# Attention, mixture of experts and gated layer on one core: two chunks of two batches become four of one

## The edit

Four chunks of one batch (576 tokens, 36 windows) take the place of the two halves. A chunk's routing, experts and gated layer run beside the next chunk's 36 windows, and only the fourth chunk's run after the last window. Expert tiles have 64 rows; the first tile of each of the 8 experts always runs, with its weights loaded in halves of 1 MB into a ring of five buffers, and an expert with more than 64 tokens in a chunk gets late tiles. The second expert product is done as two 256-column products on the two column halves of TensorE. The gated layer has 24 units of 288 tokens to a chunk. Its weights are split in high and low parts once, beside the first chunk's attention, and those of the gate and value products are stored to DRAM and loaded for each chunk; the split down weights stay on the chip. A chunk's down projection comes in ten half tiles, each in a window of the next chunk's period (windows 3 to 19).

```diff
-HALVES = 2
-TOK = B * S // HALVES
-NT = TOK // P
-MID = NT // 2
-BODY = 2 * NT
-ITS = H // 2
-KC = (S + P - 1) // P
-KL = S - (KC - 1) * P
+CH = B
+TOK = S
+NT = (TOK + P - 1) // P
+LAST = TOK - (NT - 1) * P
+KC = NT
+HP = H // 2
+VT = 2 * TOK // P
+MID = VT // 2
+WIN = HP * VT
+N = CH * WIN
 DC = DM // P
 EC = FE // P
 FC = FF // P
 HFC = FC // 2
-WP = 3
-WC = FC // WP
-XS = 96
-XT = TOK // XS
-MT = XT + NE
+XS = 64
+XT = TOK // XS - 1
+MT = NE + XT
 SLOTS = MT * XS
-TB = 3
-NB = TOK // TB
+NB = TOK // 2
+UNITS = 2 * FC
+KD = 2 * NT
...
-SB = 6
+SB = 5
+PREP = FC + FC // 2
+RING = 5
+HW = DC * FE // 2
 NEG = -3.0e38
 SCALE = float(D) ** -0.5

-
-C_ID, C_UP, C_ONE = 0, P, 2 * P
-C_THR = 3 * P
+W_ROUTE, W_RANKS, W_SCATTER, W_TURN, W_EXP = 1, 2, 3, 5, 6
+W_LATE = W_EXP + 2 * NE
+W_ADD, W_X, W_GATE = W_LATE + 1, W_LATE + 2, W_LATE + 3
+DOWN_AT = (3, 4, 5, 7, 9, 11, 13, 15, 17, 19)
+HI_AT = (1, 2) + DOWN_AT[:-2]
+
...
+            def split_store(s):
+                par = s % 2
+                sp.wait_ge(split_lo, s + 1)
+                sp.dma_start(whd[s], wh[par][:, :, :, :].rearrange("p a b c -> p (a b c)").bitcast(F32)).then_inc(split_out[par], 16)
+                sp.dma_start(wld[s], wl[par][:, :, :, :].rearrange("p a b c -> p (a b c)").bitcast(F32)).then_inc(split_out[par], 16)
+
...
+            def used(q, k):
+
+                sp.wait_ge(q["e_h" if k % 4 < 2 else "e_y"], k // 4 * 2 + k % 2 + 1)
+
+            def expert_w(m, k):
+                q, j, r = sems[m], k // 4, k % 2
+                if k >= RING:
+                    used(q, k - RING)
+                src = first_half(w1e[j], r) if k % 4 < 2 else second_half(w2e[j], r)
+                sp.dma_start(half(k % RING), src).then_inc(q["e_w"][k % RING], 16)
+
...
+            def hidden(m, j, par, r, weights):
+                q = sems[m]
+                if r == 0:
                     pe.wait_ge(q["e_Tc"], j + 1)
-                wait(pe, q["e_hc"], 2 * j + s - 1)
-                for m in range(EC // 2):
-                    f = (s * (EC // 2) + m) * P
+                    wait(pe, q["e_hc"], j)
+                for i in range(EC // 2):
+                    f = r * (EC // 2) + i
                     for c in range(DC):
                         for g in range(2):
-                            last = nc.tensor.matmul((pB, pA)[s][64 * g:64 * g + 64, m * XS:(m + 1) * XS], first_weights(q)[par][:, c, f + 64 * g:f + 64 * g + 64],
-                                                    xTe[par][:, c, :], start=c == 0, stop=c == DC - 1)
+                            last = nc.tensor.matmul(pA[64 * g:64 * g + 64, f * XS:(f + 1) * XS], weights[:, c, i * P + 64 * g:i * P + 64 * g + 64], xTe[par][:, c, :],
+                                                    start=c == 0, stop=c == DC - 1)
                 last.then_inc(q["e_h"], 1)

-            def from_hidden(q, j, jj, par, s):
-                if s == 0:
-                    pe.wait_ge(q["e_w2"][par], jj * 16 + 16)
+            def from_hidden(m, j, r, weights):
+                q = sems[m]
+                if r == 0:
                     wait(pe, q["e_yc"], j)
-                pe.wait_ge(q["e_hc"], 2 * j + s + 1)
-                for m in range(EC // 2):
-                    f = s * (EC // 2) + m
-                    last = nc.tensor.matmul(pC[0:XS, :], hT[s][:, m, :], second_weights(q)[par][:, f, :], start=f == 0, stop=f == EC - 1)
-                if s:
-                    last.then_inc(q["e_y"], 1)
+                    pe.wait_ge(q["e_hc"], j + 1)
+                for i in range(EC // 2):
+                    f = r * (EC // 2) + i
+                    for g in range(2):
+                        last = nc.tensor.matmul(pC[64 * g:64 * g + 64, 0:DM // 2], hT[:, f, :], weights[:, i, g * (DM // 2):(g + 1) * (DM // 2)],
+                                                start=f == 0, stop=f == EC - 1)
+                last.then_inc(q["e_y"], 1)
+
...
+            def unit(m, u):
+                n, fc, par = UNITS * m + u, u // 2, u // 2 % 2
+                if u == 0:
+                    pe.wait_ge(xl_ready, NT * (m + 1))
+                    wait(pe, o_copied, NT * m)
+                if u % 2 == 0:
+                    pe.wait_ge(w_in[par], (FC // 2 * m + fc // 2 + 1) * 32)
+                tok = slice(u % 2 * NB, u % 2 * NB + NB)
+                for g, (bank, left, done) in enumerate((((pA, pC)[u % 2], g_used, g_ready), ((pB, pD)[u % 2], a_ready, v_ready))):
+                    wait(pe, left, n - 1)
                     for c in range(DC):
                         nc.tensor.matmul(bank[:, 0:NB], wh[par][:, g, c, :], xh[:, c, tok], start=c == 0, stop=False)
                         nc.tensor.matmul(bank[:, 0:NB], wh[par][:, g, c, :], xl[:, c, tok], start=False, stop=False)
                         last = nc.tensor.matmul(bank[:, 0:NB], wl[par][:, g, c, :], xh[:, c, tok], start=False, stop=c == DC - 1)
-                    last.then_inc(q[done], 1)
-
-            def down(q, t, par, first=False):
-
-                wait(pe, q["o_copied"], t - 1)
-                for s in range(2):
-                    pe.wait_ge(q["a_lo"], 2 * t + s + 1)
-                    for m in range(HFC):
-                        fc = s * HFC + m
-                        if first:
-                            pe.wait_ge(q["wo_lo"], fc // WC + 1)
-                        nc.tensor.matmul((pA, pB)[par][:, :], ah[s][:, m, :], woh[:, fc, :], start=fc == 0, stop=False)
-                        nc.tensor.matmul((pA, pB)[par][:, :], ah[s][:, m, :], wol[:, fc, :], start=False, stop=False)
-                        last = nc.tensor.matmul((pA, pB)[par][:, :], al[s][:, m, :], woh[:, fc, :], start=False, stop=fc == FC - 1)
-                    last.then_inc(q["o_ready"], 1)
-
+                    last.then_inc(done, 1)
+
+            def down(m, k):
+                n, t, s = KD * m + k, k // 2, k % 2
+                if s == 0:
+                    wait(pe, o_copied, NT * m + t)
+                if k == 0:
+                    pe.wait_ge(a_ready, UNITS * (m + 1))
+                pe.wait_ge(a_lo, n + 1)
+                for f in range(HFC):
+                    fc = s * HFC + f
+                    o, hi, lo = pD[0:rows(t), :], ah[s][:, f, 0:rows(t)], al[s][:, f, 0:rows(t)]
+                    nc.tensor.matmul(o, hi, woh[:, fc, :], start=fc == 0, stop=False)
+                    nc.tensor.matmul(o, hi, wol[:, fc, :], start=False, stop=False)
+                    last = nc.tensor.matmul(o, lo, woh[:, fc, :], start=False, stop=fc == FC - 1)
+                last.then_inc(o_ready, 1)
+
+            def beside(c, w):
+                m = c - 1
+                if w == 0 and m:
+                    unit(m - 1, UNITS - 2)
+                    unit(m - 1, UNITS - 1)
+                if w == W_ROUTE:
+                    router_tiles(m)
+                if W_EXP <= w < W_LATE:
+                    j, second = (w - W_EXP) // 2, (w - W_EXP) % 2
+                    if second:
+                        expert_second(m, j)
+                        if j + 1 < NE:
+                            turn_tokens(m, j + 1, (j + 1) // 2, (j + 1) % 2)
+                    else:
+                        expert_first(m, j)
+                if w == W_X:
+                    for t in range(3):
+                        turn_x(m, t)
+                if m and down_part(w) is not None:
+                    down(m - 1, down_part(w))
+                if w == W_LATE:
+                    late_experts(m)
+                if w >= W_GATE:
+                    unit(m, 2 * (w - W_GATE))
+                    unit(m, 2 * (w - W_GATE) + 1)
+
...
+            def after(c, w):
+                m = c - 1
+                if w == W_RANKS:
+                    ranks(m)
+                if w == W_TURN:
+                    turn_tokens(m, 0, 0, 0)
+                if w == W_X:
+                    for t in range(3, NT):
+                        turn_x(m, t)

             pe.wait_ge(const_ok, 2)
+            pe.wait_ge(pads_zeroed, 3)
+            for n in range(4):
+                scores(n)
+            for c in range(CH + 1):
+                for w in range(WIN):
+                    n = c * WIN + w
+                    if n + 4 < N:
+                        scores(n + 4)
+                    if n < N:
+                        turn_probs(n)
+                    if c:
+                        beside(c, w)
+                    if n < N:
+                        attend(n)
+                    if c:
+                        after(c, w)
+            unit(CH - 1, UNITS - 2)
+            unit(CH - 1, UNITS - 1)
+            for k in range(KD):
+                down(CH - 1, k)
```

More of the change, by code:

```diff
@@ L59, in wait, with rows, build @@
         eng.wait_ge(sem, n)
-def before(n):
-    return 0 if isinstance(n, int) and n < 2 else n - 1
-def build(nc, qx, kx, vx, w9, w1, w2, wg, wv, wo, cst, out):
+def rows(t):
+    return LAST if t == NT - 1 else P
+def build(nc, qx, kx, vx, w9, w1, w2, wg, wv, wo, cst, tri, out):
```

(292 more changed lines are left out.)

1016 lines of the change are left out of this document (372 added, 644 removed).

## What the kernel has to compute

```python
def _attn_ref(q, k, v):
    scores = scale * np.matmul(q, k.transpose(0, 1, 3, 2))
    kth = np.partition(scores, -32, axis=-1)[..., -32:-31]
    scores = np.where(scores >= kth, scores, -1000000000.0)
    scores = scores - np.max(scores, axis=-1, keepdims=True)
    attn = np.exp(scores)
    attn = attn / (np.sum(attn, axis=-1, keepdims=True) + 1e-09)
    return np.matmul(attn, v)

def _moe_ref(x, w_skip, w_gate, w1, w2):
    do_compute = x @ w_skip > 0
    xc = x[do_compute]
    logits = xc @ w_gate
    e_idx = np.argmax(logits, axis=1)
    gate_w = softmax(logits)[np.arange(len(xc)), e_idx]
    for e in range(8):
        mask = e_idx == e
        h = np.maximum(xc[mask] @ w1[e], 0.0)
        y[mask] = gate_w[mask, None] * (h @ w2[e])
    out[do_compute] = xc + y

def _moe2_ref(x, w_gate, w_val, w_out):
    g = x @ w_gate
    return (g / (1.0 + np.exp(-g)) * (x @ w_val)) @ w_out

x = _attn_ref(q, k, v)             # to (2304, 512)
return _moe2_ref(_moe_ref(x, ...), ...)
```

## Where the time went without the edit

| | us |
|---|---|
| median of three runs (1406.25 to 1413.8) | 1407.45 |
| the profiled execution: its own time | 1406.41 |
| its span | 1404.6 |
| TensorE busy | 1220.5 (87%) |
| VectorE busy | 855.3 (61%) |
| GpSimd busy | 622.7 (44%) |
| ScalarE busy | 515.8 (37%) |
| mean granted TensorE clock | 0.853 of full speed |
| DMA | 133.78 MB, 95 GB/s on average |

### Profiler output for the unedited kernel

How to read it: one execution, slowest core, us unless ns; L and a number is a source line. 1 busy time by engine, 2 the same in 40 slices (tenths; PEclk the granted TensorE clock), 3 DMA queues, 4 the chain that set the end, 5 groups by cost and what they waited for, 6 DMA issues and landing times.

```text
span 1404.6 us, 25547 instructions
## 1 busy us (share of the span) xinstructions
PE 1220.5 (87%) x9536; PEld 952.3 (68%) x9536; DVE 855.3 (61%) x1704; ACT 515.8 (37%) x983; POOL 622.7 (44%) x394
## 2 busy tenths in 40 slices
PE   5878878778769999997799999989789938999899
PEld 2555555555546666664688889968556618999787
DVE  7999999999668888865998886252000022222400
ACT  3454544555324545543445444142111112222222
POOL 5666666666336555535665555133500022222143
PEclk9576665767557999997799999999989968999999
DMA  7000000000008566623011101200499651110000
GB/s 288 1 30 30 29 30 0 28 29 29 29 32 307 195 234 225 232 73 118 31 60 59 31 16 32 91 16 23 171 327 359 245 186 53 45 44 15 0 30 37
DMA packets 72078, 133.78 MB, mean 95 GB/s; under 512 B 4183, under 2 KB 28887, under 8 KB 71712
## 3 DMA queue, kind: packets, MB, share of 16 engines
q1 hardware_dynamic: 66864, 114.33, 23.4%
q0 software_dynamic: 3200, 14.67, 2.8%
q10 hardware_dynamic: 1904, 3.34, 0.7%
HBM read 114.32 MB, written 20.65 MB: 96 GB/s over the span
## 4 chain that ended last, share of the span: by engine, by line
PE 64%; issue 18%; DVE 10%; DMA 3%; POOL 3%; ACT 2%; DVEq 1%; SPq 0%; ACTq 0%; POOLq 0%
PE pC L1036 8%; PE psS L947 7%; DVE wk L746 5%; PE psTU L956 4%; PE psTU L965 4%; PE pB L1025 3%; PE pA L1025 3%; DVE m L737 3%; PE pA L1074 2%; PE pA L1088 2%; PE pA L1076 2%; DMA yg<-ys_scratch,slot 2%; PE pA L1075 2%; PE pA L1089 2%; PE pA L1090 2%
## 5 line engine op out<-in xcount | busy, mean ns | idle before, releaser
L395 POOL TENSOR_SCALAR sc<-sc,m 128x576 f32<-128x576 f32 x144 | 249.3, 1731 | 280.0 <-DVE m L737 163.6
L737 DVE MAX8 m<-wk 128x8 f32<-128x576 f32 x432 | 310.2, 745 | 0.7
L947 PE MATMUL psS<-qk 64*128 64x288 f32 (+1 forms) x576 | 237.5, 545 | 18.9 <-POOL ex L388 9.8
L746 DVE MATCH_REPLACE8 wk<-m,wk 128x576 f32<-128x576 f32 x288 | 213.8, 742 | 0.0
L397 POOL TENSOR_TENSOR ex<-sc,ex 128x576 f32<-128x576 f32 x144 | 203.2, 1411 | 12.0
L965 PE MATMUL psTU<-vb,pT 128*64 128x65 f32 x2880 | 141.4, 258 | 62.0 <-ACT pT L496 62.0
L965 PEld LDWEIGHTS psTU<-vb,pT 128*64 128x64 f32 x2880 | 120.1, 166 | 105.1 <-ACT pT L496 89.5
L956 PE MATMUL psTU<-cs,ex 128*128 128x128 f32 x720 | 141.2, 340 | 42.6 <-POOL ex L397 42.4
L956 PEld LDWEIGHTS psTU<-cs,ex 128*128 128x128 f32 x720 | 100.7, 172 | 111.9 <-POOL ex L397 72.6
L947 PEld LDWEIGHTS psS<-qk 64*128 64x128 f32 (+1 forms) x576 | 124.7, 240 | 62.8 <-issue 16.8
L485 ACT ACTIVATE sc<-psS 128x576 f32<-128x576 f32 x144 | 93.8, 652 | 189.3 <-PE psS L947 187.4
(11 more groups left out here) (141 smaller groups left out, 2046.4 us busy)
## 6 DMA issues: line engine op xcount, KB each, us to landing
w1b<-in_w SPq DMA_DIRECT2D x13, 2048.0 KB, 8.9
w2b<-in_w SPq DMA_DIRECT2D x13, 2048.0 KB, 10.2
w1c<-in_w SPq DMA_DIRECT2D x4, 2048.0 KB, 9.8
w2c<-in_w SPq DMA_DIRECT2D x4, 2048.0 KB, 11.0
wr<-in_wg SPq DMA_DIRECT2D x24, 256.0 KB, 2.9
wr<-in_wv SPq DMA_DIRECT2D x24, 256.0 KB, 3.1
wor<-in_wo SPq DMA_DIRECT2D x6, 1024.0 KB, 9.6
qk<-in_qx SPq DMA_DIRECT2D x16, 352.0 KB, 3.1
```

Source lines behind the costliest of these rows:

```text
L395: nc.gpsimd.tensor_scalar(sc[p % SB][:, :], sc[p % SB][:, :], m8[p % SB][:, TOPK - 1:TOPK], None, ALU.is_ge).then_inc(mask_ready, 1)
L737: nc.vector.max(m8[p % SB][:, 8 * r:8 * r + 8], (wk[p % 2] if r else sc[p % SB])[:, :]).then_inc(done, 1)
L746: nc.vector.match_replace(out=wk[p % 2][:, :], in_to_replace=m8[p % SB][:, 8 * r:8 * r + 8], in_values=(wk[p % 2] if r else sc[p % SB])[:, ...
L947: last = nc.tensor.matmul(psS[:, a, 0:S // 2], qk[hh][lo:hi, col:col + P], qk[hh][lo:hi, QW + a * (S // 2):QW + (a + 1) * (S // 2)], start ...
```

## Forecast, written ahead of the run

VectorE was taken to bound attention without other work, TensorE attention beside experts or units and the tail. Gain 143 (110 + 18 + 15) against cost 151 (60 + 9 + 15 + 54 + 13) gave 1415 us, between 1370 and 1465.

## Timing with the edit

Run time went up by 11.5%.

The kernel takes 1572.57 us (1567.94 to 1579.45) against 1410.62 before: 1.115 times as long, 95% interval 1.1083 to 1.1217, so 162 us slower. The forecast was 1415, between 1370 and 1465.

What follows compares the result with a forecast made beforehand.

Steps and rivals of the forecast that it cites:

- friction between engines: Whole kernel: an allowance for engines holding each other up, 13 us of the 151 us cost.
- 32 expert tiles: Expert stages: thirty-two tiles of 64 rows at an estimated 8.7 us each, 278 us, against 17 tiles and 218 us before.
- +60 for experts: TensorE in the expert stages: 278 us of tiles instead of 218, a cost of 60 us.
- +9 for units: TensorE in the gated layer: 96 units of 288 columns at 3.24 us replace 72 at 4.19, adding 9 us.
- 5.4 + 7.0 + 0.5 = 12.8: Expert stage before the change: TensorE time per expert about 12.8 us, 218 us for 17 tiles.
- nine windows of 5.6 us: Routing and gather windows: TensorE has little beside attention, idling 27 us a period; three periods instead of one add 54.
- Gain 143: Whole kernel: about 110 us from fewer attention windows without other work, 18 from the tail's gather, 15 from routing.
- cost 151: Whole kernel: experts 60, units 9, down tiles 15, routing and gather periods 54, friction 13 us.
- The strongest way to the other side: Routing and gather periods: four windows of lookahead between engines absorb them, ending at 1360 us; no separate chance given.

## Afterwards

### Why the forecast was wrong

The kernel became 11.5% slower because each expert's token tile, 128 KB, is queued on SyncE behind two 1 MB weight loads, in some windows behind four, though TensorE needs it first. TensorE waited for that tile 24 times, 93 us in all, up to 9 us at a time, and after such a wait ran its next matmuls at the lower clock (0.50 granted for 4 us after a wait of 8.5). With the tile put ahead of those two loads, and nothing else changed, the kernel took 1470 us, not 1573: 102 of the 162 us lost. A second run, in which the tile was issued in its old window and only ahead of the two loads, took 1469 us, with 3.1 us to landing in the median where it had been 7.5; so it is the place behind the loads that costs. The Trainium skill, "DMA: Bandwidth & Descriptors", section "Two DMAs through the same engine are not ordered", says that descriptors of one queue on one DMA engine start in order, though they are pipelined; these two landing times agree. The rest of the 162 us is 25 for a late expert tile, 15 for stores that hold up the same queue, and some 13 to 14 that are left with these three out; the kernel before itself was 7 us slower beside those runs.

Point by point:

- "I add 13 for friction between engines." This is the step that failed. The forecast priced an expert by TensorE's work alone and put all waits between queue and engine in that small term. The new loads of tokens and weights were never put in the order in which SyncE issues them. Where the term had 13 us, the order of that one queue alone cost about 102 + 15.
- The 15 belong to the same queue in a second way. SyncE stores the earlier chunk's output between the weight loads and waits for the down projection to do so; then the loads that it held back leave together with the next ones, ahead of the tokens. With tokens first and the late tile left out, moving the store behind the loads took the kernel from 1445 us to 1430, and the waits for tokens from 11.4 to 0.6 us.
- Late tiles were not forecast: the sum had 32 expert tiles, and 33 ran, since in one chunk one expert has more than 64 tokens. Its extra tile stands alone between the last expert and the gather, 19 us where there are 4 without it, while attention stands still; TensorE did not wait for its weights. Leaving it out gave 25 us by the medians, 18 by the period in the trace.
- The price of TensorE's work was +60 for experts and +9 for units. The units came out right, 3.18 us each against 3.24. The experts were priced too high: 3.90 + 3.60 + 0.4 us of matmuls a tile at the full clock, not 8.7, so 33 tiles are some 261 us and +43. (The price of an expert before is printed as 5.4 + 7.0 + 0.5 = 12.8; these add to 12.9, and the trace has 12.78.)
- Routing and the gather were priced at nine windows of 5.6 us in each period, 50 us. With the three losses out, these windows took 48.1 + 24.4 us in the first of the three periods, 22 more. TensorE was busy for 51 of these 72.5 us.
- Gain 143 against cost 151 made 1415 us. With the three losses out, the kernel took 1430 us, 1.0101 times the one before (1.0068 to 1.0134), some 14 us slower, where the forecast had 8. That the two are near is in part luck, since the experts were priced too high and the routing and gather windows too low. That kernel still leaves out the late tile's result, so the change was no gain even without the flaw in its queue. How the last 14 us divide was not tried.
- The strongest way to the other side, four windows of lookahead that absorb the routing and gather periods (1360 us), did not show: in that first period those windows took 8.1 us each on average, not less than 5.6. The order of work is fixed on every engine, so a wait of TensorE for tokens also stops attention: VectorE sat idle 244 us waiting for copied scores, and 180 with the tokens first.
- The weights as such, 132 MB instead of 68, were not the limit. With half of each load left out the three periods beside attention shortened by 3 us at most, and with full loads, moving the stores of the earlier chunk's output behind them gave back 15 of the 17 us that half loads had given without the late tile.

### What to carry to other kernels

When loads are rearranged, write down for each queue the order in which they are issued beside the order in which they are needed; a small tile that is needed next belongs ahead of the large ones that are needed later, and a store that waits for another engine behind the loads that need not. A stage that has more transfers than before is priced by its engine's work only after that. In a profile, the sign is a small transfer that stands on the chain of waits and whose time to landing there is several times its shortest; a long landing off that chain cost nothing here.

### What was not expected of the hardware

While TensorE waited for the 128 KB tile, the DMA engines moved 385 GB/s for 8.5 us: the queue was not idle but busy with the wrong bytes. That tile's shortest time to landing was 2.4 us, its longest 13.0.

In the first chunk's attention the clock column does not tell how fast TensorE ran. It shows 0.68 in the kernel after and 1.00 with tokens first, but the score products ran no faster at the 1.00: 648 ns and 722 ns on average from 20 to 200 us (second number behind the bar). In the four later periods of these two runs the higher clock does go with less busy time for the same matmuls.

```profile
L868 PE MATMUL psS<-qk 64*128 64x288 f32 (+1 forms) x133 | 67.3, 648 | 0.7 <-ACT sc L498 0.7
L868 PE MATMUL psS<-qk 64*128 64x288 f32 (+1 forms) x128 | 73.1, 722 | 0.7 <-ACT sc L498 0.7
```
